# TensorE work of an attention and gated-MLP kernel recast as two arrays of 64 rows

### Which function is being tuned?

```python
# x 4 x 4096 x 192, weight_gen 4 x 4096 x 8 x 7; moe weights 192 x 1536, 192 x 1536, 1536 x 192; all float32
w = softmax(weight_gen, axis=-1)                       # 7 taps for each of 8 heads of 24 features
out = np.einsum('bshk,bskhg->bshg', w, x_unf)          # x_unf: the last 7 tokens, zeros ahead of each sequence
x = out.reshape(B * S, D)
g = x @ w_gate
silu = g * (1.0 / (1.0 + np.exp(-g)))
val = x @ w_val
return (silu * val @ w_out).astype(np.float32)
```

### Which lines change?

The 192 features are three chunks of 64. The array is used as two halves of 64 rows: the upper half (partitions 0 to 63) computes gate while the lower computes value. Each product of `up` is 64 features deep, 128 wide and 512 columns, issued as a pair, one matmul to each half, into two banks of PSUM. Nine pairs a slot (three chunks, each high x high, low x high and high x low) stand for the ten matmuls of before. Chunks 0 and 1 of the tokens lie on one half of the partitions and are needed on the other as well, so five DMAs a group copy them over (`xt_swap`, and the second half of `xt_tail`). `down` keeps the weights stationary: five pairs of 512 columns, each half taking 64 of the 128 hidden features of the slot. Its sums lie with the features in the partitions and in two halves, so they are copied (ACT), added (DVE), the tail moved and added, then transposed back by TensorE in slot 4 and copied out by ACT. Both sets of transposes are of 64 rows, 12 instructions each instead of 6 for the one set of before. `up` of slot 10 finishes only after the convolution of the next group is done. Constants that order the slots change as shown; waits, loads and splits of the weights follow the new layout.

```diff
+HALF = P // 2
+CHUNKS = D // HALF
...
-CONV_IN_SLOT = [2, 1, 1, 1, 2, 1, 1, 2, 1, 1, 0, 0]
+CONV_IN_SLOT = [2, 0, 1, 1, 1, 2, 2, 1, 2, 1, 0, 0]
 XT_SLOT = 10
+OT_SLOT = 4
 DOWN_IN_SLOT = [(-3, -2), (-1,), (), (0,), (1,), (2,), (3,), (4,), (5,), (6,), (7,), (8,)]
 OUT_SLOT = 1
+SHIFT_SLOT = 2
...
+        xt_main = [sb(f"xt_main{i}", [P, 2, GCOLS], F32R) for i in range(2)]
+        xt_swap = [sb(f"xt_swap{i}", [P, 2, GCOLS], F32R) for i in range(2)]
+        xt_tail = [sb(f"xt_tail{i}", [P, 2, GCOLS], F32R) for i in range(2)]
...
+        sum_main = sb("sum_main", [P, GCOLS])
+        sum_tail = sb("sum_tail", [P, GCOLS])
+        other_tail = sb("other_tail", [P, GCOLS // 2])
+        total_tail = sb("total_tail", [P, GCOLS // 2])
...
+        gate_ps = [ps[:, i * 512:(i + 1) * 512] for i in (0, 2)]
+        value_ps = [ps[:, i * 512:(i + 1) * 512] for i in (1, 3)]
+        down_main = [ps[:, (4 + 2 * h) * 512:(5 + 2 * h) * 512] for h in range(2)]
+        down_tail = [ps[:, (5 + 2 * h) * 512:(6 + 2 * h) * 512] for h in range(2)]
...
+            def spread_xt(g, par):
+                for part, ready in ((0, xt_hi_done), (1, xt_split)):
+                    sp.wait_ge(ready, 2 * g + 1)
+                    for h in range(2):
+                        sp.dma_start(xt_swap[par][h * HALF:(h + 1) * HALF, part, :].bitcast(F32),
+                                     xt_main[par][HALF - h * HALF:P - h * HALF, part, :].bitcast(F32)
+                                     ).then_inc(xt_swapped[part], 16)
+                sp.wait_ge(xt_split, 2 * g + 2)
+                sp.dma_start(xt_tail[par][TAIL:P].bitcast(F32),
+                             xt_tail[par][0:TAIL].bitcast(F32)).then_inc(xt_doubled, 16)
+            spread_xt(0, 0)
...
             def transposes(g, par):
...
+                banks = gate_ps[free_bank(XT_SLOT)], value_ps[free_bank(XT_SLOT)]
                 for t in range(GT):
+                    for h, dst in enumerate(banks):
+                        rows = slice(h * HALF, (h + 1) * HALF)
+                        last = nc.tensor.transpose(dst[:, t * HALF:(t + 1) * HALF],
+                                                   attn_main[rows, t, :], ident[rows, rows])
+                for u in range(GT // 2):
+                    for h, dst in enumerate(banks):
+                        rows = slice(h * HALF, (h + 1) * HALF)
+                        last = nc.tensor.transpose(dst[:, (GT + u) * HALF:(GT + u + 1) * HALF],
+                                                   attn_tail[rows, u * P:(u + 1) * P], ident[rows, rows])
                 last.then_inc(xt_ready, 1)
+            def out_transposes(n):
+                banks = gate_ps[free_bank(OT_SLOT)], value_ps[free_bank(OT_SLOT)]
+                for t in range(GT):
+                    for h, dst in enumerate(banks):
+                        rows = slice(h * HALF, (h + 1) * HALF)
+                        nc.tensor.transpose(dst[:, t * HALF:(t + 1) * HALF],
+                                            sum_main[rows, t * P:(t + 1) * P], ident[rows, rows])
...
+                last.then_inc(ot_ready, 1)
+            def up(n, j, par, first, final):
+                gate, value = slice(0, HALF), slice(HALF, P)
+                if j == 0:
+                    pe.wait_ge(xt_hi_done, 2 * n + 1)
+                    pe.wait_ge(xt_split, 2 * n + 2)
+                if first and j * P % WCOLS == 0:
+                    k = j * P // WCOLS
+                    pe.wait_ge(weights_lo, CHUNKS * (k + 1) + 2 * (k > 0))
+                q, b = slot(n, j), bank(j)
+                cols = slice(j * P, (j + 1) * P)
+                if j in (OT_SLOT + 1, XT_SLOT + 1):
+                    pe.wait_ge(hid_done, q)
+                elif j > 0 and not (first and j < 2):
+                    pe.wait_ge(hid_done, q - 1)
+                if j == OT_SLOT + 2 and not first:
+                    pe.wait_ge(out_copied, n)
+                own, last, other = (0, 1), (2, 2), (1, 0)
+                for chunks in (own, other, last):
+                    if chunks == last and j == OT_SLOT and not first:
+                        pe.wait_ge(hid_done, q)
+                        pe.wait_ge(tail_added, n)
+                    if chunks == last and j == XT_SLOT and not final:
+                        pe.wait_ge(hid_done, q)
+                        pe.wait_ge(conv_steps, (n + 2) * NC)
+                    for wt, part in ((up_hi, 0), (up_lo, 0), (up_hi, 1)):
+                        if j == 0 and chunks == other and wt is up_hi:
+                            pe.wait_ge(xt_swapped[part], 32 * (n + 1))
+                        if j == 0 and chunks == last and wt is up_hi and part == 0:
+                            pe.wait_ge(xt_doubled, 16 * (n + 1))
+                        x = {own: xt_main, other: xt_swap, last: xt_tail}[chunks][par][:, part, :]
+                        opens = chunks == own and wt is up_hi and part == 0
+                        ends = chunks == last and part == 1
+                        g = nc.tensor.matmul(gate_ps[b], wt[chunks[0]][gate, cols], x[gate],
+                                             start=opens, stop=ends)
+                        v = nc.tensor.matmul(value_ps[b], wt[chunks[1]][value, cols], x[value],
+                                             start=opens, stop=ends)
+                g.then_inc(gate_ready, 1)
+                v.then_inc(value_ready, 1)
+            def down(n, j, first=False):
                 if j == 0 and first:
-                    pe.wait_ge(xt_hi_done, 1)
+                    pe.wait_ge(weights_lo, CHUNKS + 2)
                 elif j == 0:
...
+                    pe.wait_ge(sums_added, 2 * n)
+                pe.wait_ge(hi_done, slot(n, j) + 1)
+                main_hi, main_lo, tail = (down_w[:, j, i * P:(i + 1) * P] for i in range(3))
+                for w, x, sums, opens in ((main_hi, hid_hi, down_main, True), (main_lo, hid_hi, down_main, False),
+                                          (tail, hid_hi, down_tail, True), (main_hi, hid_lo, down_main, False),
+                                          (tail, hid_lo, down_tail, False)):
+                    if w is main_hi and x is hid_lo:
+                        pe.wait_ge(lo_done, slot(n, j) + 1)
+                    for h in range(2):
+                        rows = slice(h * HALF, (h + 1) * HALF)
+                        last = nc.tensor.matmul(sums[h], w[rows], x[j % RING][rows, :],
+                                                start=opens and j == 0, stop=x is hid_lo and j == MT - 1)
                 last.then_inc(down_done, 1)
...
             def group(n, par, first=False, final=False):
                 for j in range(MT):
-                    up(n, j, par, first)
+                    up(n, j, par, first, final)
+                    if j == OT_SLOT and not first:
+                        out_transposes(n - 1)
+                    if j == XT_SLOT and not final:
+                        transposes(n + 1, 1 - par)
                     for k in DOWN_IN_SLOT[j]:
                         if k >= 0:
                             down(n, k, first)
                         elif not first:
                             down(n - 1, MT + k)
-                    if j == XT_SLOT and not final:
-                        transposes(n + 1, 1 - par)
...
+            pe.wait_ge(hid_done, slot(NG, 0))
+            pe.wait_ge(tail_added, NG)
+            out_transposes(NG - 1)
...
+            def copy_sums(n):
                 act.wait_ge(down_done, slot(n, MT))
-                if not first:
-                    act.wait_ge(out_copied, n)
-                nc.scalar.copy(out_half[:].rearrange("p (t d) -> p t d", t=GT),
-                               down_ps[:, :, D:2 * D]).then_inc(half_copied, 1)
-            def group(n, par, final=False):
+                nc.scalar.copy(sum_main[:], down_main[0]).then_inc(sums_copied, 1)
+                nc.scalar.copy(sum_tail[:], down_tail[0]).then_inc(sums_copied, 1)
+            def move_tail(n):
+                act.wait_ge(sums_added, 2 * n + 2)
+                nc.scalar.copy(other_tail[0:HALF, :], sum_tail[HALF:P, 0:GCOLS // 2])
+                nc.scalar.copy(other_tail[HALF:P, :],
+                               sum_tail[0:HALF, GCOLS // 2:GCOLS]).then_inc(tail_moved, 1)
+            def copy_out(n, par, stores):
+                act.wait_ge(ot_ready, n + 1)
+                act.wait_ge(out_free[par], 16 * (stores + 1))
+                both = both_banks(OT_SLOT)
+                tiles = out_sb[par][:].rearrange("p (t d) -> p t d", d=D)
+                nc.scalar.copy(tiles[:, :, 0:P].rearrange("p t (h d) -> p t h d", h=2),
+                               both[:, :, 0:GT * HALF].rearrange("p h (t d) -> p t h d", d=HALF))
+                nc.scalar.copy(tiles[:, :, P:D].rearrange("p (h u) d -> p h u d", h=2),
+                               both[:, :, GT * HALF:GT * HALF * 3 // 2].rearrange("p h (u d) -> p h u d", d=HALF)
```

(125 more changed lines are left out.)

57 lines of the change are left out of this document (17 added, 40 removed).

### What did one profiled run look like?

How to read it: one execution, slowest core, us unless ns; L and a number is a source line. 1 busy time by engine, 2 the same in 40 slices (tenths; PEclk the granted TensorE clock), 3 DMA queues, 4 the chain that set the end, 5 groups by cost and what they waited for, 6 DMA issues and landing times.

```text
span 1400.6 us, 20078 instructions
## 1 busy us (share of the span) xinstructions
PE 1351.4 (96%) x7104; PEld 1182.2 (84%) x7104; DVE 998.3 (71%) x1372; ACT 514.3 (37%) x925; POOL 57.9 (4%) x45
## 2 busy tenths in 40 slices
PE   0988999999999999999999999999999999999998
PEld 0877788888888888888888888888888888888887
DVE  8879976766776766776766776766776766776753
ACT  3344333333333333433333333333333333333332
POOL 7311100000000000000000000000000000000000
PEclk9999999999999999999999999999999999999999
DMA  9000100110100110110110110110110110110000
GB/s 285 32 37 29 40 27 24 40 39 29 39 33 18 39 39 28 39 38 12 39 39 28 39 39 11 39 39 28 39 39 11 39 39 28 39 39 11 11 12 12
DMA packets 13534, 52.21 MB, mean 37 GB/s; under 512 B 1488, under 2 KB 5072, under 8 KB 13392
## 3 DMA queue, kind: packets, MB, share of 16 engines
q1 hardware_dynamic: 13520, 52.04, 11.0%
HBM read 39.45 MB, written 12.58 MB: 37 GB/s over the span
## 4 chain that ended last, share of the span: by engine, by line
PE 93%; DVE 5%; issue 1%; DMA 0%; POOL 0%; ACT 0%; SPq 0%; DVEq 0%; POOLq 0%
PE ps L391 20%; PE ps L369 13%; PE ps L377 12%; PE ps L370 12%; PE ps L373 12%; PE ps L378 12%; PE ps L393 9%; DVE attn L534 2%; DVE hid_lo L558 1%; PE ps L342 1%; DVE prod L529 1%; PE ps L346 0%; DVE hid L596 0%; DMA slab<-in_x 0%; DVE stat L578 0%
## 5 line engine op out<-in xcount | busy, mean ns | idle before, releaser
L596 DVE TENSOR_TENSOR hid<-ps,silu 128x512 f32<-128x512 f32 x384 | 265.2, 691 | 353.5 <-PE ps L378 348.7
L461 ACT ACTIVATE silu<-ps 128x512 f32<-128x512 f32 x384 | 229.7, 598 | 744.7 <-PE ps L378 740.1
L391 PE MATMUL ps<-down_w,hid_hi 128*128 128x384 f32 x1536 | 455.5, 354 | 4.4 <-DVE hid_lo L558 4.2
L393 PE MATMUL ps<-down_w,hid_lo 128*128 128x192 f32 x1536 | 385.5, 251 | 0.0
L369 PE MATMUL ps<-xt_hi,up_hi 128*128 128x512 f32 x768 | 312.7, 407 | 0.6 <-ACT xt_hi L193 0.3
L391 PEld LDWEIGHTS ps<-down_w,hid_hi 128*128 128x128 f32 x1536 | 288.9, 188 | 20.9 <-DVE hid_lo L558 5.9
L393 PEld LDWEIGHTS ps<-down_w,hid_lo 128*128 128x128 f32 x1536 | 292.8, 191 | 14.7
L377 PE MATMUL ps<-xt_tail,tail_hi 128*128 128x512 f32 x768 | 304.0, 396 | 0.1
L370 PE MATMUL ps<-xt_hi,up_lo 128*128 128x512 f32 x768 | 303.1, 395 | 0.0
L373 PE MATMUL ps<-xt_lo,up_hi 128*128 128x512 f32 x768 | 302.7, 394 | 0.3 <-DVE xt_lo L547 0.3
L378 PE MATMUL ps<-xt_tail,tail_lo 128*128 128x512 f32 x768 | 300.1, 391 | 0.0
(11 more groups left out here) (40 smaller groups left out, 347.2 us busy)
## 6 DMA issues: line engine op xcount, KB each, us to landing
slab<-in_x SPq DMA_DIRECT2D x30, 960.0 KB
out<-out_sb SPq DMA_DIRECT2D x32, 384.0 KB, 2.3
probs<-in_weight_gen SPq DMA_DIRECT2D x1, 3136.0 KB, 15.1
slab<-in_x SPq DMA_DIRECT2D x2, 840.0 KB
down_raw<-in_moe_w_out SPq DMA_DIRECT2D x1, 1152.0 KB, 9.9
up_raw<-in_moe_w_gate SPq DMA_DIRECT2D x4, 192.0 KB, 8.8
tail_raw<-in_moe_w_gate SPq DMA_DIRECT2D x8, 96.0 KB, 8.7
up_raw<-in_moe_w_val SPq DMA_DIRECT2D x4, 192.0 KB, 8.5
```

What stands on the lines that cost most here:

```text
L391: nc.tensor.matmul(down_ps[:, t, 0:2 * D], hid_hi[j % RING][:, rows], w, start=j == 0, stop=False)
L393: last = nc.tensor.matmul(down_ps[:, t, 0:D], hid_lo[j % RING][:, rows], w[:, 0:D], start=False, stop=j == MT - 1)
L461: nc.scalar.activation(silu[j % 2][:], gate_ps[bank(par, j)], ACT.Silu).then_inc(silu_done, 1)
L596: nc.vector.tensor_tensor(hid[j % RING][:], value_ps[bank(par, j)], silu[j % 2][:], ALU.mult).then_inc(hid_done, 1)
```

### How long did it take before?

| | busy us | share of the span | instructions |
|---|---|---|---|
| PE (TensorE matmul) | 1351.4 | 96% | 7104 |
| PEld (TensorE weight load) | 1182.2 | 84% | 7104 |
| DVE | 998.3 | 71% | 1372 |
| ACT | 514.3 | 37% | 925 |

### What happened to the run time?

The kernel now needs 0.71% more time.

The changed kernel takes 1412.66 us (median of four, 1411.05 to 1414.63) against 1402.22 us of the kernel before in the same session: a ratio of 1.0071, 95% interval 1.0056 to 1.0085. The profiled execution spans 1412.9 us, the one of before 1400.6 us, so the traces account for 12.3 us.

What follows compares the result with a forecast made beforehand. TensorE was taken to bound the kernel. A group at 41.8 - 2.7 + 1.9 + 1.1 = 42.1 us gave +10 us over 32 groups, start and end some 5 us: 1402 + 15 = about 1416 us, range 1350 to 1490 us.

Steps and rivals of the forecast that it cites:

- The pace of a pair: In up and down: two halves run side by side at one full matmul's pace, 0.228 us; 2.7 us less a group.
- The transposes: On TensorE, 24 transposes a group instead of 6, at 0.10 us of loading each: 1.9 us more a group.
- its way to the other side: Halves load weights side by side, transposes cost half, matmul gap partly closes: about 1365 us; chance of faster by over 0.2% 0.37.
- The new waits: TensorE's added waits, for the convolution in slot 10 and for the DMAs over the halves: 1.1 us a group.
- The convolution wait of slot 10: In slot 10 TensorE gets there before slot 9's last convolution step ends: 0.9 us lost a group.
- The copies over the halves: DMAs over the halves land about when they are needed; 0.2 us a group allowed.
- A steady group: A group goes from 41.8 us to 42.1 us, so 32 groups add 10 us.
- Start and end: A longer tail at the end (sums, tail, transposes, copy) and a DMA at the start: together some 5 us.

### Why was the prediction right in its number and wrong in its account?

**What made the kernel slower.** The change made the steady groups faster, 41.63 against 41.91 us, and the first three (0 to 2) slower, 158.3 against 143.2 us; that and a longer start and end (1.4 and 3.8 us) make the 12 us. In the first three groups the softmax for the later groups, the late softmax, delays ScalarE and VectorE, and TensorE now runs into waits there in places where it used to have a spare bank of PSUM: it waited 10.5 us for hid, where before it waited 0.2 us, and 13.3 instead of 6.6 us for the convolution. With that part of the softmax left out of both, the changed kernel took 1382.1 us and the one before 1384.8 us, so the order of the two turns round.

**The pace of a pair: right, for a better reason.** The forecast was that two half-height matmuls run side by side at the pace of one full one, 0.228 us, as two weight loads of 0.10 us just fit in. Pairs start every 0.227 us. The loads do not take turns, though: both halves load at the same moment. The 14 pairs of a slot take 3.17 us (forecast 3.19), and a full slot before took 3.45 us (forecast 3.42), so the pairs saved 3.1 us a group instead of 2.7 us.

**The transposes: the step that failed.** The forecast gave each of 24 transposes a load of 0.10 us, 1.9 us a group more than before. Twelve take 0.34 us, 24 take 0.7 us, where the six of before took 0.6 us. The term is 0.1 us a group, not 1.9 us; 56 us of the forecast's cost over 31 groups were not there. With every transpose issued twice the kernel took only 6 us more. Loads side by side, which the forecast had as its way to the other side, would halve the cost, to 1.2 us. The rest is that pairs of transposes follow each other at 0.06 us, where full ones took 0.11 us; a half-height transpose also has only 64 columns to move instead of 128, and no run parts that from its height. The trace before could not show it, having no matmul of half height.

**The new waits: right in place, too small in sum.** The convolution wait of slot 10 was forecast with 0.9 us and measured 0.67 us. The copies over the halves were allowed 0.2 us and cost 1.1 us: the tail's copy stands behind four others in the queue, is issued 0.5 us after its data is ready and takes 3.0 us to land. The forecast worked out no landing time; the one transfer it had a time for took 2.3 us. Not seen were a wait of 0.15 us in slot 4 and the slow matmuls behind a wait or a change of work, 0.33 instead of 0.23 us, seven or so a group. Together 2.7 us a group instead of 1.1 us. That most of this, 2.1 us a group, was idle time that other work can fill is shown: with down products put between the chunks of slot 0 the kernel took 1384.7 us, with slot 10's transposes moved behind its down product as well 1360.9 us, and with slot 4's too 1351.4 us.

**A steady group** was forecast at 42.1 us and took 41.63 us, so 10 us of loss over 32 groups were forecast where 8 us of gain came.

**The first three groups: missed.** The forecast priced them like all others. The trace before had VectorE busy for 93, 83 and 93% of them and for 70% of a steady stretch, and the change takes away slack: the bank of slot 4 is used again in slot 5, and slot 10 needs the convolution earlier. It cost 15.0 us. Part of what fills VectorE there is a stall that both kernels have: beside each of the eight GpSimd steps of the late softmax one VectorE instruction of under 1 us took 2.3 to 3.7 us. How much of the 15.0 us is the clock is known only as a bound: the granted clock fell to 0.93, 0.93 and 0.88 in these groups (before 0.93, 1.00 and 0.97), each time during or right behind a wait of TensorE of 2.8 to 5.4 us, to the 1.2 GHz level, where pairs start 0.42 us apart instead of 0.23 us. Worked out from these shares and the groups' lengths, an estimate, the clock withheld 13.8 us of full-speed time, before 5.0 us, so it can have cost at most some 9 us more than before, of the 15.0 us. It came back in full with the late softmax left out, but no run parts the waits from the clock.

**Start and end** were forecast at 5 us and cost 5.2 us.

The sum, 1416 us, was near 1412.7 us because an error of 56 us against the change (transposes) met errors of about 50 and 15 us for it (waits and restarts, the first groups), with the pairs 0.4 us a group, some 12 us, better than counted. That it came so near is luck, and so is the direction: by the forecast the steady groups lost and by the measurement they gained.

### What carries over to other kernels?

Two half-height arrays are worth having when all matmuls around them are of half height too and each pair stands next to each other in the program: a pair costs one matmul, its loads nothing extra, and a change between 64 and 128 rows costs 0.23 us. When TensorE reaches a wait too early, first look for other work of its own to put ahead of the wait; moving three groups of instructions turned this change from 0.7% slower to 3.7% faster. And price the untypical groups at the start apart from the steady ones: here they are where the other engines were full and where lost slack showed.

### What did the runs show that was not expected?

- The weight loads of the two halves start within 0.01 us of each other and take 0.18 us each. A single load of full height takes 0.19 us. Back to back, among transposes, pairs of half-height loads follow each other at 0.06 us and full ones at 0.11 us. The Trainium skill says under "TensorEngine Tiling (Array Packing)", Key Properties, that tiles can load weights and multiply in parallel; the trace agrees with these numbers.
- The halves keep no common order: with gate's nine matmuls ahead of value's nine, value's first started with gate's sixth, and a slot took 3.72 us where strict order would take 5.2 us.
- A change between 64 and 128 rows cost 0.23 us, with no weights loaded ahead over it.
- The first or second matmul behind a wait takes 0.33 us to the next instead of 0.23 us, at the full granted clock.
- A VectorE instruction that ran beside a GpSimd step of the late softmax (2.9 to 3.5 us on 128x1568) took 2.3 to 3.7 us instead of under 1 us, eight times in each kernel. With these steps left out the mean `hid_lo` of the first three groups was 0.68 us again instead of 1.24 us. Which operands make it wait was not tried.
